# First router of an attention plus two-MoE kernel: the four feature chunks of the logits in four column strips of the array

## The chip, the cores and the metric

One NeuronCore of one Trainium2 chip runs the whole program. The metric is the device time of one execution in microseconds, as the median of several runs. In what follows PE is the matmul engine (TensorE), DVE the vector engine, ACT the scalar engine, POOL is GpSimd, and SP is the engine that only issues DMAs.

## The reference

Three stages follow one another. `q`, `k`, `v` have the shape 4 x 8 x 576 x 64. Everything is fp32.

```python
x = attention(q, k, v, M_prev, z_prev, beta)      # causal softmax mixed with a memory read; 2304 rows of 512
# first router and FFN: 8 experts, D=512, F=1024
do_compute = x @ w_skip > 0
logits = x[do_compute] @ w_gate
e_idx = argmax(logits); gate = softmax(logits)[e_idx]
x[do_compute] += gate * (relu(x @ w1[e_idx]) @ w2[e_idx])
# second router and FFN, on all rows
xn = x / (norm(x) + 1e-6);  en = expert_emb / (norm(expert_emb) + 1e-6)
logits = xn @ en.T / tau
out = gate2 * (relu(x @ w1'[e]) @ w2'[e])
```

## The kernel before

After attention all of x lies in SBUF as `x[128, J, 512]`, with J = 20 row tiles of 128 rows (KC = 4 feature chunks of 128, G = 5 groups of GT = 4 row tiles). The stage around the change is the **first router**, which stands between the last attention pair and the first FFN unit. Each engine has its own program in order, and they meet only at semaphores.

PE turns x, because the contraction must lie on the partitions. For each of the 20 steps m = (group g, chunk c), `turn_x(m)` (L1191) makes four 128x128 transposes into one of two PSUM banks `pT_ps`. ACT (even c, L691) and DVE (odd c, L905) copy the turned 128x512 block to `xTr` in SBUF. Then PE multiplies it (L1225): the stationary operand is `wr[:, c, :]`, with 17 columns (8 gate columns, the skip column, 8 expert embeddings for the second router), and the moving operand is the 512 turned rows. The four chunks of a group accumulate in PSUM. DVE copies the 17x512 result to `lgT` (L907), and `turn_columns(g)` (L1202) turns it back in four small transposes into `lg_ps`, where one column range per row tile collects the logits of all 20 tiles. PE runs one transpose step ahead of the matmul. At the end it makes `elen_ps`, the squared lengths of the embeddings (L1231), and turns the last group.

ACT also takes the squares of x for the norms of the second router: 20 times `Square` with `accum_out` into column E of `lg2` (L696), two behind each of its ten copies.

DVE then runs one chain, each step waiting for the one before: copies of the logits, mask, `lg2` (L910 to L915), maximum and one-hot (L931 to L940). PE ranks the rows by prefix counts (L1238 to L1242). DVE makes the table of unit ends `tab` (L950 to L958), the places `pos`, and the sorting tables `at_least`, `unit_hot`, `row_hot` (L972 to L985), which for both routers lie over `x`. So L969 and L970 wait until x has been stored and all squares are taken. PE sorts with 20 matmuls (L1248), and DVE writes `ids` and `gates` (L988, L989).

POOL waits for `lg2_made` and for all 20 squares (L562, L563), stores `lg2` to `lg_mid` with eight DMAs (L565, L567), waits for x and for these stores to have landed (L583, L584), waits for `ids_ready`, and only then issues `gather_rows`, the gather of the first unit's rows (L572). The first FFN unit starts from that gather. The scatter of updated rows into `lg_mid` (L617) comes later on the same queue.

Of the kernel before, what the change touches and what calls it, by code (L numbers as in the profile page):

```python
# [5 lines left out]
def attention_and_two_routed_ffns(  # L6
# [21 lines left out]
    ALU = mybir.AluOpType  # L28
    ACT = mybir.ActivationFunctionType
    X = mybir.AxisListType.X  # L30
# [3 lines left out]
    P = 128  # L34
# [3 lines left out]
    KC = C // P  # L38
# [34 lines left out]
    with ctx:  # L73
        def sb(name, shape, dt=fp32):
            return ctx.enter_context(nc.sbuf_tensor(name, shape, dt))
# [4 lines left out]
        def sem(name):  # L80
            return ctx.enter_context(nc.semaphore(name))
# [23 lines left out]
        for i in range(NT - 1):  # L105
# [22 lines left out]
        rev = sb("rev", [P, E])  # L128
        ones = sb("ones", [P, P])
        unit_row1 = sb("unit_row1", [P, MAXU + 1])  # L130
# [5 lines left out]
        EW = 2 * E + 1  # L136
        wr = sb("wr", [P, KC, EW])
        wr_emb = wr[:, :, E + 1:EW]
# [49 lines left out]
        t_flat = t_both[:, :, :, :, :].rearrange("p t i h d -> p (t i h d)")  # L188
        xTr = t_flat[:, 0:2 * C].rearrange("p (a c) -> p a c", a=2)
        lgT = pr[0:EW, 2 * C:4 * C].rearrange("p (a n) -> p a n", a=2)  # L190
        sq = pr[:, 0:C]
        yT = t_flat[:, 0:C].rearrange("p (c n) -> p c n", c=KC)
# [3 lines left out]
        over_x = x[:, :, :].rearrange("p j c -> p (j c)")  # L196
        row_hot = [over_x[:, 0:J * n].rearrange("p (j u) -> p j u", j=J) for n in UNIT]
        at_least = [over_x[:, J * n:J * (n + m + 1)].rearrange("p (j u) -> p j u", j=J) for n, m in zip(UNIT, MAXUS)]
        unit_hot = [over_x[:, J * (n + m + 1):J * (n + 4 * m + 1)].rearrange("p (j t u) -> p j t u", j=J, t=3)
                    for n, m in zip(UNIT, MAXUS)]  # L200

# [17 lines left out]
        G = J // GT  # L219
        lgT_ps = [pS[0:EW, 512 * n:512 * n + GT * P] for n in range(2)]  # L220
        lg_ps = pA[:, 0:J * EW].rearrange("p (j e) -> p j e", j=J)
        rank_ps = pB[:, 0:J * E].rearrange("p (j e) -> p j e", j=J)
# [50 lines left out]
        r_kept_act = sem("r_kept_act")  # L273
        r_kept_dve = sem("r_kept_dve")
        r_columns = sem("r_columns")
        r_columns_kept = sem("r_columns_kept")
        r_squared = sem("r_squared")
        r_logits = sem("r_logits")
        lg2_made = sem("lg2_made")
# [222 lines left out]
        def _(pool):  # L502
            chain = [0]

            def link(ins):
                chain[0] += 1
                ins.then_inc(pool_chain, 1)
                pool.wait_ge(pool_chain, chain[0])
# [16 lines left out]
            link(pool.memset(onesb[:, :], 1.0))  # L525
            link(pool.memset(ones[:, :], 1.0))
            link(pool.iota(token[:, :].rearrange("p (b i) -> p b i", b=B), [[S, B], [P, NT]], base=-int(FAR),
# [20 lines left out]
            for p in range(NP + 1):  # L548
# [78 lines left out]
        def _(act):  # L627
# [36 lines left out]
            for s in range(STEPS + 2):  # L664
# [16 lines left out]
                else:  # L681
                    nc.scalar.activation(probs[:, prob_at[i]:prob_at[i] + S].rearrange("p (a k) -> p a k", a=2),
                                         score_ps[s % 2][:, :, 0:HALFW], ACT.Exp, bias=nmax[:, p % 2, i, 0:1],
                                         accum_out=den[:, p % 2, i, 0:1]).then_inc(exped, 1)

            for l in range(2):
                if l == 0:
                    for m in range(0, G * KC, 2):

                        act.wait_ge(r_turned, m + 1)  # L690
                        nc.scalar.copy(xTr[:, 0, :], pT_ps[0][:, :]).then_inc(r_kept_act, 1)  # L691
                        for j in range(m, m + 2):

                            if j >= 1:
                                act.wait_ge(r_squared, j)
                            nc.scalar.activation(sq, x[:, j, :], ACT.Square, accum_out=lg2[:, j, E:E + 1]).then_inc(r_squared, 1)  # L696
# [56 lines left out]
        def _(dve):  # L753
# [140 lines left out]
            for l in range(2):  # L894
                if l == 0:
# [4 lines left out]
                    nc.vector.tensor_tensor(emb_sq[:, :, :], wr_emb, wr_emb, ALU.mult).then_inc(emb_squared, 1)  # L900
                    for g in range(G):
                        for c in range(1, KC, 2):

                            dve.wait_ge(r_turned, g * KC + c + 1)
                            nc.vector.tensor_copy(xTr[:, 1, :], pT_ps[1][:, 0:512]).then_inc(r_kept_dve, 1)  # L905
                        dve.wait_ge(r_columns, g + 1)
                        nc.vector.tensor_copy(lgT[:, g % 2, :], lgT_ps[g % 2]).then_inc(r_columns_kept, 1)  # L907

                    dve.wait_ge(r_logits, 1)
                    rlink(nc.vector.tensor_copy(lg[:, :, :], lg_ps[:, :, 0:E]))  # L910
                    rlink(nc.vector.tensor_scalar(tmpj[:, :], lg_ps[:, :, E], 0.0, None, ALU.is_gt))
                    rlink(nc.vector.tensor_tensor(mask[:, :], tmpj[:, :], valid[:, :], ALU.mult))
                    nc.vector.tensor_copy(lg2[:, :, 0:E], lg_ps[:, :, E + 1:EW]).then_inc(lg2_made, 1)
                    dve.wait_ge(emb_summed, 1)
# [60 lines left out]
                rlink(nc.vector.scalar_tensor_tensor(lo[:, :], hi[:, :], -float(UNIT[l]), pos[:, :], ALU.mult, ALU.add))  # L975
                rlink(nc.vector.tensor_tensor(unit_hot[l][:, :, 2, :], at_least[l][:, :, 0:MAXUS[l]], at_least[l][:, :, 1:MAXUS[l] + 1],
                                              ALU.subtract))
                for t, value in ((0, token), (1, ss)):
                    ins = nc.vector.tensor_tensor(unit_hot[l][:, :, t, :], unit_hot[l][:, :, 2, :],
                                                  value[:, :].unsqueeze(2).to_broadcast([P, J, MAXUS[l]]), ALU.mult)  # L980
# [72 lines left out]
        def _(pe):  # L1053
# [136 lines left out]

            def turn_x(m):  # L1191

                g, c = divmod(m, KC)
                if m >= 2:

                    pe.wait_ge(r_kept_dve if m % 2 else r_kept_act, m // 2)
                for t in range(GT):
                    last = nc.tensor.transpose(pT_ps[m % 2][:, t * P:(t + 1) * P], x[:, g * GT + t, c * P:(c + 1) * P],
                                               ident[:, :])
                last.then_inc(r_turned, 1)  # L1200

            def turn_columns(g):  # L1202

                pe.wait_ge(r_columns_kept, g + 1)
                for t in range(GT):
                    last = nc.tensor.transpose(lg_ps[:, g * GT + t, :], lgT[:, g % 2, t * P:(t + 1) * P],
                                               ident[0:EW, 0:EW])
                return last

# [7 lines left out]
            pe.wait_ge(emb_kept, 1)  # L1217
            for m in range(G * KC):
                g, c = divmod(m, KC)
                if m + 1 < G * KC:  # L1220
                    turn_x(m + 1)
                if g and c == 1:
                    turn_columns(g - 1)
                pe.wait_ge(r_kept_dve if m % 2 else r_kept_act, m // 2 + 1)
                last = nc.tensor.matmul(lgT_ps[g % 2], wr[:, c, :], xTr[:, m % 2, :], start=c == 0, stop=c == KC - 1)  # L1225
                if c == KC - 1:
                    last.then_inc(r_columns, 1)

            pe.wait_ge(emb_squared, 1)
            for c in range(KC):  # L1230
                last = nc.tensor.matmul(elen_ps, ones[:, :], emb_sq[:, c, :], start=c == 0, stop=c == KC - 1)  # L1231
            last.then_inc(emb_summed, 1)
            turn_columns(G - 1).then_inc(r_logits, 1)

# [142 lines left out]
```

## Time and profile before

| | |
|---|---|
| time before, median of 3 | 843.03 us (841.33 to 844.32) |
| profiled execution, its own time | 844.47 us |
| its span, first to last instruction | 842.7 us |
| mean granted TensorE clock | 0.927 |
| PE busy | 727.1 us (86%) |
| DVE / ACT / POOL busy | 262.4 / 261.1 / 139.0 us |
| first router, from PE's first transpose to the gather of the first unit | 260.1 to 319.9 us |

The page gives busy shares per engine and the chain that ended last; the timeline gives starts, durations and what an engine waited for. The record of a matmul covers its passage through the array, so matmuls overlap, and the distance of starts or the chain's figure tells what one costs. An fp32 matmul leaves two records, one for each of its two passes; a transpose leaves one. PEclk is the granted clock, in parts of 2.4 GHz.

### The profile page before, as it was taken

The numbers are of one execution on the slowest core, as the hardware profiler recorded it, in microseconds if no ns is written. First come the engines' busy times: TensorE is split into PE (matmuls) and PEld (weight loads), VectorE is DVE, ScalarE is ACT, GpSimd is POOL, SyncE is SP. The second block draws the span as 40 slices with busy tenths as digits, with TensorE's granted clock in tenths as the row PEclk, the third lists the DMA queues.
The fourth block names the chain that finished last, engine by engine and source line by source line (L and its number), as shares of the span: only waits on it lengthen the run. The fifth ranks groups of instructions, "written<-read, shape, count | busy, mean of one in ns | idle before, by whom it ended". The sixth has DMA issues, their size and how long they took to land.

```text
span 842.7 us, 13965 instructions
## 1 busy us (share of the span) xinstructions
PE 727.1 (86%) x5110; PEld 504.1 (60%) x5111; DVE 262.4 (31%) x684; ACT 261.1 (31%) x711; POOL 139.0 (16%) x144
## 2 busy tenths in 40 slices
PE   6999999999998927687876048999999999999994
PEld 3666666666663324454554046867777776868672
DVE  3677576776762370212112250100000000001010
ACT  4656556666564501222222201111111111111110
POOL 3122122211210020212122000111111111111110
PEclk9999999999998967988889557999999999999998
DMA  5245556466416000587824321111018751000100
GB/s 117 46 107 163 136 147 187 100 179 160 110 58 228 1 4 3 204 324 293 331 85 182 113 115 38 37 37 37 25 54 329 289 194 37 30 32 32 37 25 12
DMA packets 103434, 97.77 MB, mean 116 GB/s; under 512 B 71576, under 2 KB 76248, under 8 KB 103392
## 3 DMA queue, kind: packets, MB, share of 16 engines
q1 hardware_dynamic: 96640, 86.62, 32.2%
q0 software_dynamic: 5344, 10.55, 4.0%
q8 instruction: 26, 0.43, 0.2%
q10 hardware_dynamic: 1408, 0.04, 0.1%
q14 instruction: 16, 0.13, 0.0%
HBM read 89.78 MB, written 11.90 MB: 121 GB/s over the span
## 4 chain that ended last, share of the span: by engine, by line
PE 77%; DMA 7%; DVE 6%; SPq 4%; issue 4%; ACT 1%; POOLq 0%; POOL 0%; DVEq 0%
PE out_ps L1295 17%; PE pS L1282 14%; PE out_ps L1143 6%; PE out_ps L1326 5%; PE pS L1087 5%; PE ring L1282 5%; DMA probs<-x_mid,next_ids 4%; PE ring L1117 4%; PE pS L1225 2%; PE ring L1253 2%; DMA w<-in_k_dram 2%; PE ring L1069 2%; PE pS L1103 2%; PE ring L1154 2%; PE pS L1248 2%
## 5 line engine op out<-in xcount | busy, mean ns | idle before, releaser
L1295 PE MATMUL out_ps<-w,probs 128*128 128x512 f32 x352 | 154.7, 592 | 0.0
L1282 PEld LDWEIGHTS pS<-probs,w 128*128 128x128 f32 x1056 | 123.8, 195 | 11.5 <-issue 10.1
L1282 PE MATMUL pS<-probs,w 128*128 128x128 f32 x1056 | 124.0, 278 | 1.0 <-ACT probs L710 1.0
L1295 PEld LDWEIGHTS out_ps<-w,probs 128*128 128x128 f32 x352 | 65.2, 190 | 73.7 <-issue 73.7
L746 ACT ACTIVATE probs<-pS 128x256 f32<-128x256 f32 x66 | 25.3, 383 | 236.1 <-PE pS L1282 236.1
L652 ACT COPY pT<-ring 128x512 f32<-128x512 f32 (+3 forms) x128 | 59.7, 493 | 69.0 <-PE ring L1117 56.7
L1045 DVE TENSOR_SCALAR pT<-out_ps,this_gate 128x512 f32<-128x512 f32 x22 | 16.5, 750 | 191.1 <-PE out_ps L1295 191.1
L572 POOL DMA_INDIRECT probs<-x_mid,next_ids x34 | 34.1, 1002 | 223.3 <-PE ring L1253 131.5
L678 ACT ACTIVATE probs<-pS,nmax 128x128 f32<-128x128 f32 (+3 forms) x128 | 66.4, 528 | 2.3 <-DVE nmax L863 2.3
L863 DVE TENSOR_REDUCE nmax<-pS 128x2 f32<-128x256 f32 (+1 forms) x64 | 52.6, 821 | 41.0 <-PE pS L1091 41.0
L1143 PE MATMUL out_ps<-pT,w 128*64 128x128 f32 (+2 forms) x960 | 64.2, 265 | 0.8 <-DVE w L853 0.8
L1143 PEld LDWEIGHTS out_ps<-pT,w 128*64 128x64 f32 (+1 forms) x960 | 45.5, 136 | 15.8 <-issue 11.4
L1087 PE MATMUL pS<-w 64*128 64x128 f32 (+3 forms) x256 | 53.4, 495 | 0.7 <-DVE w L780 0.7
L1253 PE MATMUL ring<-ident,probs 128*128 128x128 f32 x136 | 23.1, 296 | 35.3 <-DMA probs<-x_mid,next_ids 26.5
L1117 PE MATMUL ring<-ident,probs 128*128 128x128 f32 x320 | 49.4, 276 | 1.9 <-DVE t_both L834 1.0
L577 POOL DMA_INDIRECT out_dram<-pT,this_ids x22 | 22.4, 1017 | 148.3 <-issue 121.6
L555 POOL TENSOR_SCALAR rphi<-w 128x576 f32<-128x576 f32 x16 | 26.3, 1645 | 118.7 <-DVE w L780 118.7
L710 ACT COPY probs<-ring 128x512 f32<-128x512 f32 (+1 forms) x34 | 17.5, 516 | 83.8 <-PE ring L1253 82.6
L1326 PE MATMUL out_ps<-w,probs 128*64 128x512 f32 x160 | 41.4, 664 | 2.0 <-ACT probs L736 1.2
L1282 PE MATMUL ring<-probs,w 128*128 128x128 f32 x352 | 42.9, 275 | 0.0
L1306 PE MATMUL pS<-w,probs 128*64 128x256 f32 x320 | 40.4, 404 | 1.3 <-ACT probs L710 1.3
L1282 PEld LDWEIGHTS ring<-probs,w 128*128 128x128 f32 x352 | 41.1, 192 | 0.0
(193 smaller groups left out, 833.1 us busy)
## 6 DMA issues: line engine op xcount, KB each, us to landing
w<-in_moe_w_dram SPq DMA_DIRECT2D x128, 512.0 KB, 6.8
w<-in_q_dram SPq DMA_DIRECT2D x32, 128.0 KB, 4.8
w<-in_k_dram SPq DMA_DIRECT2D x32, 128.0 KB, 4.0
w<-in_v_dram SPq DMA_DIRECT2D x32, 128.0 KB, 2.4
x_mid<-x SPq DMA_DIRECT2D x8, 512.0 KB, 3.3
probs<-x_mid,next_ids POOLq DMA_INDIRECT x34, 3.3
w<-in_q_dram SPq DMA_DIRECT2D x16, 32.0 KB, 4.6
w<-in_k_dram SPq DMA_DIRECT2D x16, 32.0 KB, 4.1
```

The costliest lines, as they stand in the source:

```text
L572: pool.indirect_dma_start(out=xrow[0:UNIT[l], :], out_offset=None, in_=x_mid[:, :], in_offset=bass.IndirectOffsetOnAxis(ap=which, axis=0), ...
L652: nc.scalar.copy(pT[0:r, (p * NT + i) % 2, at:at + width], bank("prob", p, (i, j))[0:r, 0:width]).then_inc(pkept, 1)
L678: nc.scalar.activation(probs[:, at:at + KW[i]], score_ps[s % 2][:, h, 0:KW[i]], ACT.Exp, bias=nmax[:, p % 2, i, h:h + 1], accum_out=den[:, ...
L863: nc.vector.tensor_reduce(nmax[:, p % 2, i, :], score_ps[s % 2][:, :, 0:KW[i]], X, ALU.max, negate=True).then_inc(maxed, 1)
L1087: nc.tensor.matmul(dst[:, h, 0:KW[i]], qT[p % 2][d, i * P:(i + 1) * P], kT[p % 2][d, 0:KW[i]], start=True, stop=False)
L1117: last = nc.tensor.transpose(dst[:, n * P:(n + 1) * P], probs[:, at:at + P], ident[:, :])
L1143: last = nc.tensor.matmul(dst, raw[p % 2][2][0:k, kb, d], src[0:k, at:at + n], start=kb == 0, stop=kb == i)
L1253: last = nc.tensor.transpose(xt_ps[:, c * U:(c + 1) * U], xrow[:, c * P:(c + 1) * P], ident[0:U, 0:U])
L1282: last = nc.tensor.matmul(h_ps[f // 2][:, f % 2 * U:(f % 2 + 1) * U], w1_sb[n][:, c, f * P:(f + 1) * P], xT[:, c, :], start=c == 0, stop=c ...
L1295: last = nc.tensor.matmul(y_ps[:, :], hT[:, f, :], w2_sb[n][:, f, :], start=f == 0, stop=f == FC - 1)
L1306: last = nc.tensor.matmul(h0_ps[g][a * M:(a + 1) * M, :], xT[:, c, 0:M], w1_sb[n][:, c, a * HF + g * HQ:a * HF + (g + 1) * HQ], start=c == ...
L1326: last = nc.tensor.matmul(y_ps[a * M:(a + 1) * M, :], hT0[:, f, a * M:(a + 1) * M], w2_sb[n][:, a * (FC // 2) + f, :], start=f == 0, stop= ...
```

## The change

PE now turns all four chunks of a group before it multiplies: `turn_x(g)` writes 16 transposes to four banks (three `ring` banks and `out_ps`), and `xTr` has room for two whole groups. The four matmuls of a group go to four column strips: the weights of a chunk are padded from 17 to 32 columns, chunk c writes PSUM partitions 32c to 32c+31, each with its own start and stop, with no accumulation over chunks. DVE copies 128x512 instead of 17x512. `turn_columns` turns it as four 128x128 transposes. A reduction on DVE (`fold_columns`) adds the four strips of each row tile. PE's order is `turn_x(g)`, `logits(g-1)`, `turn_columns(g-2)`.

The squares leave the copies. ACT takes four of them after the last `logits`, and 16 after its `Exp` of the softmax; their unused output goes to PSUM (`ring[1]`). The sorting tables of the first router move from `x` to other buffers, and the wait for stored x and taken squares moves from the first to the second router's tables. `ones` is now written behind the last attention pair, and `elen_ps` follows the last `turn_columns`.

```diff
-        wr = sb("wr", [P, KC, EW])
+        wr = sb("wr", [P, KC, P // KC])
...
+        xTr = [pr[:, 0:KC * C].rearrange("p (a c) -> p a c", a=KC), flat[:, 0:KC * C].rearrange("p (a c) -> p a c", a=KC)]
+        lgT = t_flat[:, 0:2 * C].rearrange("p (a n) -> p a n", a=2)
...
+        row_hot = [t_flat[:, 0:J * n0].rearrange("p (j u) -> p j u", j=J),
+                   over_x[:, 0:J * n1].rearrange("p (j u) -> p j u", j=J)]
...
+        xr_ps = ring + [out_ps]
+        sq = ring[1][:, 0:C]
+        lgT_ps = [pS[:, 512 * n:512 * n + GT * P] for n in range(2)]
+        lg_ps = pS[:, 1024:1024 + GT * P]
...
+            link(pool.memset(ones, 1.0))
             pool.iota(unit_row[0], [[UNIT[0], MAXUS[0] + 1]], base=0, channel_multiplier=0,
...
-                        for j in range(m, m + 2):
...
+                    for g in range(G):
+                        if g >= 2:
+                            act.wait_ge(r_columns, g - 1)
+                        for c in range(0, KC, 2):
+
+                            act.wait_ge(r_turned, g * KC + c + 1)
+                            nc.scalar.copy(xTr[g % 2][:, c, :], xr_ps[c][:, :]).then_inc(r_kept_act, 1)
+                    act.wait_ge(r_columns, G)
+                    square_rows(0, 4)
...
+                if l == 0:
+                    square_rows(4, J)
...
+                    def fold_columns(g):
+
+                        dve.wait_ge(r_columns_done, g + 1)
+                        nc.vector.tensor_reduce(lgr[:, g * GT:(g + 1) * GT, :],
+                                                lg_ps.rearrange("p (t c e) -> p t e c", t=GT, c=KC)[:, :, 0:EW, :],
+                                                X, ALU.add).then_inc(r_folded, 1)
+
+                    for g in range(G + 1):
+                        if g < G:
+                            if g >= 2:
+                                dve.wait_ge(r_columns, g - 1)
+                            for c in range(1, KC, 2):
+
+                                dve.wait_ge(r_turned, g * KC + c + 1)
+                                nc.vector.tensor_copy(xTr[g % 2][:, c, :], xr_ps[c][:, :]).then_inc(r_kept_dve, 1)
+                        if g >= 1:
+                            dve.wait_ge(r_columns, g)
+                            nc.vector.tensor_copy(lgT[:, (g - 1) % 2, :], lgT_ps[(g - 1) % 2]).then_inc(r_columns_kept, 1)
+                        if g >= 2:
+                            fold_columns(g - 2)
+                    fold_columns(G - 1)
...
-                if l == 0:
+                if l == 1:
 
                     dve.wait_ge(x_stored, X_STORES)
                     dve.wait_ge(r_squared, J)
...
+            def logits(g):
+
+                pe.wait_ge(r_kept_act, 2 * g + 2)
+                pe.wait_ge(r_kept_dve, 2 * g + 2)
+                if g >= 2:
+                    pe.wait_ge(r_columns_kept, g - 1)
+                W = P // KC
+                for c in range(KC):
+                    last = nc.tensor.matmul(lgT_ps[g % 2][c * W:(c + 1) * W, :], wr[:, c, :], xTr[g % 2][:, c, :],
+                                            start=True, stop=True)
+                last.then_inc(r_columns, 1)
+
+            def turn_columns(g):
+
+                pe.wait_ge(r_columns_kept, g + 1)
+                if g:
+                    pe.wait_ge(r_folded, g)
                 for t in range(GT):
...
+                    last = nc.tensor.transpose(lg_ps[:, t * P:(t + 1) * P], lgT[:, g % 2, t * P:(t + 1) * P], ident[:, :])
+                last.then_inc(r_columns_done, 1)
...
+            for g in range(1, G + 2):
+                if g < G:
+                    turn_x(g)
+                if g <= G:
+                    logits(g - 1)
+                if g >= 2:
+                    turn_columns(g - 2)
```

## Rows read from the trace of the kernel before

**Rows 1.** Chain that ended last, in order of time: start us, us, what.
```profile
260.21 1.90 PE ring L1198 x8
262.11 1.82 PE pS L1225 x2
...
286.16 0.59 PE ring L1198 x4
286.75 0.96 PE pS L1225 x2
...
291.40 0.35 PE out_ps L1206 x4
...
296.49 0.34 DVE lg L910
...
297.68 0.24 DVE lm L931
...
318.63 0.20 DVE ids L988
...
319.93 2.56 DMA probs<-x_mid,ids
```

**Rows 2.** PE's timeline: start us, us, engine, line, out<-in, shapes, count; one step.
```profile
276.48 0.27 PE L1198 MATMUL ring<-ident,x 128*128 128x128 f32 x1
276.69 1.03 PE L1225 MATMUL pS<-t_both,wr 128*17 128x512 f32 x2
277.65 0.66 PE L1198 MATMUL ring<-ident,x 128*128 128x128 f32 x4
```

**Rows 3.** PE's timeline in the first FFN, and ACT's first reader behind it.
```profile
333.39 0.65 PE L1326 MATMUL out_ps<-w,probs 128*64 128x512 f32 x2 [0.33 <-ACT probs L736]
...
333.39 3.65 PE L1326 MATMUL out_ps<-w,probs 128*64 128x512 f32 x16 [0.33 <-ACT probs L736]
...
337.08 0.58 ACT L740 COPY probs<-out_ps 64x512 f32<-64x512 f32 x1 [2.70 <-PE out_ps L1326]
```

**Rows 4.** Busy time by stretch: us, PE, PEld, DVE, ACT, POOL, PEclk, DMA share, GB/s.
```profile
262.70:266.10 3.40, 3.40 (x8) 0.85 (x6) 0.14 (x1) 1.64 (x5) 0.00 (x0) 0.50 0.95 349
266.10:269.50 3.40, 3.40 (x13) 1.06 (x12) 0.69 (x1) 1.64 (x6) 0.00 (x0) 1.00 1.03 406
508.50:511.90 3.40, 2.37 (x11) 1.98 (x10) 0.00 (x0) 0.58 (x1) 1.02 (x1) 0.50 0.16 25
```

**Rows 5.** PE's timeline near the start of the program, transposes on both sides.
```profile
14.76 1.92 PE L1069 MATMUL ring<-ident,w 128*128 128x128 f32 x8
...
18.57 0.50 PE L1117 MATMUL ring<-ident,probs 128*128 128x128 f32 x3
```

**Rows 6.** Timeline of DVE and ACT in the router: copies, the reduction nearest in size.
```profile
295.16 0.68 DVE L907 COPY probs<-pS 17x512 f32<-17x512 f32 x1 [1.13 <-PE pS L1225]
...
265.01 0.58 ACT L691 COPY t_both<-ring 128x512 f32<-128x512 f32 x1 [1.76 <-PE ring L1198]
...
303.35 0.45 DVE L953 TENSOR_REDUCE cnt<-probs 128x8 f32<-128x280 f32 x1
```

**Rows 7.** ACT's timeline: two squares of the twenty, and the softmax's Exp.
```profile
265.49 0.63 ACT L696 ACTIVATE probs<-x 128x512 f32<-128x512 f32 x1
266.02 0.19 ACT L696 ACTIVATION_READ_ACCUMULATOR probs<-x 128x1 f32 x1
266.25 0.63 ACT L696 ACTIVATE probs<-x 128x512 f32<-128x512 f32 x1
...
298.30 0.34 ACT L704 ACTIVATE rphi<-rphi 128x160 f32<-128x160 f32 x1 [4.90 <-DVE rphi L932]
```

**Rows 8.** POOL's timeline, first and last of eight stores, and the gather.
```profile
297.92 1.03 POOL L565 DMA_DIRECT2D lg_mid<-lg  x1 [38.22 <-DVE lg L913]
...
302.92 0.55 POOL L567 DMA_DIRECT2D lg_mid<-lg  x1
...
319.93 1.04 POOL L572 DMA_INDIRECT probs<-x_mid,ids  x1 [16.47 <-DVE probs L989]
```

**Rows 9.** Line 567 in the stretch of its last issue: time to landing.
```profile
DMA to landing us min/median/max: 5.2/5.2/5.2
```

More of the change, by code:

```diff
@@ L128, in attention_and_two_routed_ffns @@
         rev = sb("rev", [P, E])
-        ones = sb("ones", [P, P])
         unit_row1 = sb("unit_row1", [P, MAXU + 1])
@@ L188, in attention_and_two_routed_ffns @@
         t_flat = t_both[:, :, :, :, :].rearrange("p t i h d -> p (t i h d)")
-        xTr = t_flat[:, 0:2 * C].rearrange("p (a c) -> p a c", a=2)
-        lgT = pr[0:EW, 2 * C:4 * C].rearrange("p (a n) -> p a n", a=2)
-        sq = pr[:, 0:C]
+        xTr = [pr[:, 0:KC * C].rearrange("p (a c) -> p a c", a=KC), flat[:, 0:KC * C].rearrange("p (a c) -> p a c", a=KC)]
+        lgT = t_flat[:, 0:2 * C].rearrange("p (a n) -> p a n", a=2)
+        at1 = at0 + C + 2 * MAXUS[0] + 1
+        ones = pr[:, at1:at1 + P]
+        lgr = pr[:, at1 + P:at1 + P + J * EW].rearrange("p (j e) -> p j e", j=J)
         yT = t_flat[:, 0:C].rearrange("p (c n) -> p c n", c=KC)
@@ L196, in attention_and_two_routed_ffns @@
         over_x = x[:, :, :].rearrange("p j c -> p (j c)")
[L197 to L200, printed above, removed]
+        n0, m0 = UNIT[0], MAXUS[0]
+        n1, m1 = UNIT[1], MAXUS[1]
+        row_hot = [t_flat[:, 0:J * n0].rearrange("p (j u) -> p j u", j=J),
+                   over_x[:, 0:J * n1].rearrange("p (j u) -> p j u", j=J)]
+        at_least = [pr[:, 0:J * (m0 + 1)].rearrange("p (j u) -> p j u", j=J),
+                    over_x[:, J * n1:J * (n1 + m1 + 1)].rearrange("p (j u) -> p j u", j=J)]
+        in_unit = [pr[:, J * (m0 + 1):J * (2 * m0 + 1)].rearrange("p (j u) -> p j u", j=J),
+                   over_x[:, J * (n1 + m1 + 1):J * (n1 + 2 * m1 + 1)].rearrange("p (j u) -> p j u", j=J)]
+        unit_hot = [flat[:, 0:J * 2 * m0].rearrange("p (j t u) -> p j t u", j=J, t=2),
+                    over_x[:, J * (n1 + 2 * m1 + 1):J * (n1 + 4 * m1 + 1)].rearrange("p (j t u) -> p j t u", j=J, t=2)]
         pS = pb("pS", [P, 2048])
@@ L219, in attention_and_two_routed_ffns @@
         G = J // GT
-        lgT_ps = [pS[0:EW, 512 * n:512 * n + GT * P] for n in range(2)]
-        lg_ps = pA[:, 0:J * EW].rearrange("p (j e) -> p j e", j=J)
+        xr_ps = ring + [out_ps]
+        sq = ring[1][:, 0:C]
+        lgT_ps = [pS[:, 512 * n:512 * n + GT * P] for n in range(2)]
+        lg_ps = pS[:, 1024:1024 + GT * P]
         rank_ps = pB[:, 0:J * E].rearrange("p (j e) -> p j e", j=J)
@@ L274, in attention_and_two_routed_ffns @@
         r_kept_dve = sem("r_kept_dve")
+        r_folded = sem("r_folded")
         r_columns = sem("r_columns")
@@ L277, in attention_and_two_routed_ffns @@
         r_squared = sem("r_squared")
-        r_logits = sem("r_logits")
+        r_columns_done = sem("r_columns_done")
         lg2_made = sem("lg2_made")
@@ L525, in _ @@
             link(pool.memset(onesb[:, :], 1.0))
-            link(pool.memset(ones[:, :], 1.0))
+            link(pool.memset(wr[:, :, EW:P // KC], 0.0))
             link(pool.iota(token[:, :].rearrange("p (b i) -> p b i", b=B), [[S, B], [P, NT]], base=-int(FAR),
@@ L684, in _, with square_rows @@
                                          accum_out=den[:, p % 2, i, 0:1]).then_inc(exped, 1)
+            def square_rows(j0, j1):
+                for j in range(j0, j1):
+                    if j >= 1:
+                        act.wait_ge(r_squared, j)
+                    nc.scalar.activation(sq, x[:, j, :], ACT.Square, accum_out=lg2[:, j, E:E + 1]).then_inc(r_squared, 1)
             for l in range(2):
                 if l == 0:
-                    for m in range(0, G * KC, 2):
-                        act.wait_ge(r_turned, m + 1)
-                        nc.scalar.copy(xTr[:, 0, :], pT_ps[0][:, :]).then_inc(r_kept_act, 1)
-                        for j in range(m, m + 2):
-                            if j >= 1:
-                                act.wait_ge(r_squared, j)
-                            nc.scalar.activation(sq, x[:, j, :], ACT.Square, accum_out=lg2[:, j, E:E + 1]).then_inc(r_squared, 1)
+                    for g in range(G):
[6 more added lines that the diff above has]
+                    square_rows(0, 4)
                 else:
@@ L900, in _ @@
                     nc.vector.tensor_tensor(emb_sq[:, :, :], wr_emb, wr_emb, ALU.mult).then_inc(emb_squared, 1)
[L901 to L907, printed above, removed]
@@ L909, in _ @@
-                    dve.wait_ge(r_logits, 1)
-                    rlink(nc.vector.tensor_copy(lg[:, :, :], lg_ps[:, :, 0:E]))
-                    rlink(nc.vector.tensor_scalar(tmpj[:, :], lg_ps[:, :, E], 0.0, None, ALU.is_gt))
+                    def fold_columns(g):
[3 more added lines that the diff above has]
+                                                X, ALU.add).then_inc(r_folded, 1)
@@ L912, in _ @@
+                    fold_columns(G - 1)
+                    dve.wait_ge(r_folded, G)
+                    rlink(nc.vector.tensor_scalar(tmpj[:, :], lgr[:, :, E], 0.0, None, ALU.is_gt))
                     rlink(nc.vector.tensor_tensor(mask[:, :], tmpj[:, :], valid[:, :], ALU.mult))
-                    nc.vector.tensor_copy(lg2[:, :, 0:E], lg_ps[:, :, E + 1:EW]).then_inc(lg2_made, 1)
+                    rlink(nc.vector.tensor_copy(lg[:, :, :], lgr[:, :, 0:E]))
+                    nc.vector.tensor_copy(lg2[:, :, 0:E], lgr[:, :, E + 1:EW]).then_inc(lg2_made, 1)
@@ L1189, in _, with turn_x @@
                     values(*divmod(s - 3, NT))
[L1191 to L1200, printed above, removed]
+            def turn_x(g):
+                for c in range(KC):
+                    if g:
+                        pe.wait_ge(r_kept_dve if c % 2 else r_kept_act, 2 * (g - 1) + c // 2 + 1)
+                    for t in range(GT):
+                        last = nc.tensor.transpose(xr_ps[c][:, t * P:(t + 1) * P], x[:, g * GT + t, c * P:(c + 1) * P],
+                                                   ident[:, :])
+                    last.then_inc(r_turned, 1)
+            def logits(g):
[4 more added lines that the diff above has]
+                W = P // KC
+                for c in range(KC):
+                    last = nc.tensor.matmul(lgT_ps[g % 2][c * W:(c + 1) * W, :], wr[:, c, :], xTr[g % 2][:, c, :],
+                                            start=True, stop=True)
+                last.then_inc(r_columns, 1)
             def turn_columns(g):
                 pe.wait_ge(r_columns_kept, g + 1)
+                if g:
+                    pe.wait_ge(r_folded, g)
                 for t in range(GT):
-                    last = nc.tensor.transpose(lg_ps[:, g * GT + t, :], lgT[:, g % 2, t * P:(t + 1) * P],
-                                               ident[0:EW, 0:EW])
-                return last
+                    last = nc.tensor.transpose(lg_ps[:, t * P:(t + 1) * P], lgT[:, g % 2, t * P:(t + 1) * P], ident[:, :])
+                last.then_inc(r_columns_done, 1)
             pe.wait_ge(added, NP)
@@ L1217, in _ @@
             pe.wait_ge(emb_kept, 1)
[L1218 to L1227, printed above, removed]
+            for g in range(1, G + 2):
[5 more added lines that the diff above has]
+                    turn_columns(g - 2)
             pe.wait_ge(emb_squared, 1)
+            pe.wait_ge(tables_set, 1)
             for c in range(KC):
```

5 lines of the change are left out of this document (2 added, 3 removed).

## The prediction

> **What bounds the kernel now.** I read the chain of waits first. From 260.21 to 296.49 it is PE almost without a break: a steady step of one chunk is four transposes (0.59 us) and one logits matmul (0.96 us), and a group of four such steps with its turn back (0.35 us) takes 6.55 us [rows 1]. The reader should see that no copy and no wait stands between the PE rows: ACT and DVE are hidden, and PE's own work is the bound. From 296.49 to the gather at 319.93 the chain is DVE's, with PE's ranking and sorting inside it. The stage's end is that gather; all of the FFN work hangs on it. So I price the change as a shift of the gather, with everything behind it moved along.
>
> The timeline of PE splits the step. One record lasts 0.27 us, and three warm transposes in a row take 0.50 [rows 5], so one passes every (0.50 - 0.27)/2 = 0.11. A logits matmul is two passes 0.43 us apart (1.03 with the passage of the last). Each change between the 128-column form and the 17-column form costs about 0.1: from the last transpose at 276.48 to the matmul at 276.69 it is 0.21 instead of 0.11, and from there to the next transposes at 277.65 it is 0.96 instead of 0.86 [rows 2].
>
> **PE's part.** Removed are 4 x 0.96 of matmuls and eight changes of form a group. Added are four passes side by side, twice. The row that decides is the first FFN's second matmul, whose halves go to two column strips: 16 passes of 512 columns would take 16 x 0.43 = 6.9 us one after another, but their records span 3.65 us and the reader on ACT starts 3.69 us after the first; the first two passes start together at 333.39 [rows 3]. That is 8 slots of 0.43 for 16 passes: two strips overlap in full, in fp32. Four strips are not in the trace. The bounds: two slots for a group's eight passes (0.86 us) if four strips behave as two do, or all eight passes one after another (3.4 us, 3.84 with a change of form between chunks). I take two slots plus 0.1 for the staggered weight loads, since the nearest row shows full overlap.
>
> A group then costs 16 x 0.11 = 1.75 of transposes, 0.1 change, 0.96 logits, 0.1 change, and 4 x 0.11 = 0.44 for the turn back, now 128x128: 3.35 us instead of 6.55. DVE carries per group two copies of about 0.69, the copy of columns at 0.68 (its cost is by 512 elements, not by 17 partitions), and the fold of 272 elements, which I price at the 0.45 of a reduction of 280 [rows 6]: 2.5 us, under 3.35. ACT carries 2 x 0.58. Both stay hidden, DVE with 0.8 us a group to spare; it would become the bound if the fold took over 1.3 us.
>
> The start is cold: until 266.1 the granted clock is 0.50 (1.2 GHz) although PE is busy [rows 4], and eight transposes take 1.90 in the chain [rows 1], some 0.21 each and the passage of the last. Sixteen take 3.4: 260.2 to 263.6. The second group's run cold until 266.1 (about 12 of them) and then warm, done at 266.6. Logits(0) is dispatched by 267.7. Three full groups of 3.35 with a change of form lead to 277.8, and logits(4) is finished at L = 279.0. Before, the same event was the start of the copy at 295.16 [rows 6]. PE's part is worth **16.2 us**.
>
> **DVE's tail.** Before, from that copy to the maximum L931 took 297.68 - 295.16 = 2.5 us [rows 1]. Now: copy 0.7, the waiting fold of group 3 (0.5; the single `lg_ps` bank makes the last turn wait for it), the last turn 0.6 to 0.7, the fold 0.45, then the four small steps as before (1.2). That is 3.6: **1.1 us lost**. `elen_ps`, 1 us of PE, runs beside the small steps and costs nothing; if that cover were gone it would cost under 1 us. The memset of `ones` on POOL lies under PE's transposes. The DVE chain from the maximum to the gather, 319.93 - 297.68 = 22.25, has the same operations on other buffers. So by this path the gather is at L + 3.6 + 22.25 = L + 25.9 = 304.9.
>
> **The squares and what is late next.** They were worth nothing on ACT before, since PE was the bound. Moved, they stand ahead of POOL's stores. One square takes 0.76 from start to start [rows 7]. Four after L: done at L + 3.1. The softmax's Exp can start at L + 4.2 and takes 0.34. Sixteen more: 12.2, done at L + 16.8. POOL wakes 0.3 later, at L + 17.1. Before, the first store was issued at 297.92, the last at 302.92, landed 5.2 us later at 308.1: 10.2 us for the eight [rows 8, 9]. All have landed at L + 27.3. POOL's gather comes about 1.0 after what releases it (L988 and L989 end at about 318.93, gather at 319.93 [rows 1, 8]), so at **L + 28.2 = 307.2**, 2.3 us behind the DVE path. Behind POOL's wait for these stores stand its wait for `ids_ready`, the gather, and with it PE's first unit. What was an idle slack of 11.8 us (308.1 to 319.93) is used up. Squares written to PSUM instead of SBUF have no row here; ACT's copy to SBUF of the same size takes 0.58 [rows 6] against the square's 0.63, so I bound them at 0.70 to 0.82 each, which moves the gather by about 1 us either way, and take 0.76.
>
> **Sum.** 319.93 - 307.2 = 12.7 us. The waits that move to the second router's tables have been satisfied for 150 us by then and cost nothing. The profiled execution has 844.47 us, 842.7 of span and 1.8 around it, and lies 1.4 above the median; it goes to 831.8, the median from 843.03 to **830.3**. Later units go in and out of the low clock whatever I do; a shift may give or cost 1 to 1.5 us there.
>
> **Rivals.**
> *The squares stay hidden* (the squares run faster, or the stores land sooner than with POOL's backlog): the DVE path rules, gather at 304.9, 828.0 us. For it: the margin is only 2.3 us. Against it: the row of landings.
> *Passes in order.* If the array takes the two passes of one chunk before it looks at the next chunk, a chunk's first pass only overlaps the last pass of its neighbour: five slots instead of two, 3 x 0.43 x 5 = 6.4 us, 836.7; pairs of strips give three slots, 832.4. Against it: 16 passes in 8 slots rather than 9, and the common start [rows 3]. The Trainium skill ("TensorE: Matmul & The Clock Gate", Part 3) says that matmuls keep strict program order in start and end; where two passes stand behind one another in the queue, that rule is this rival.
> *The clock.* PE now begins with 32 transposes before its first matmul. If these do not raise the clock, it rises only about when the logits begin: the rest of group 1 and logits(0) run at 1.2 GHz, +1.4 us, 831.7; and if it stays at 1.2 GHz for the whole stage, each of the three full groups costs 3.0 more and the ends 2.9, together 12, and the gain is nearly gone: 842.4. Against it: the clock rose near 17 us, since eight transposes take 1.92 before it and three take 0.50 behind it, after a stretch that was more than half transposes, while at 508.5 to 511.9 PE was busy 2.37 of 3.4 us, half of it matmuls, and stayed at 0.50 [rows 4, 5]. The Trainium skill (same page, Part 4) says that transposes do not count as PE activity for the clock; by it the late rise would be the forecast. The rows of this case speak against it, so I leave it the smaller chance.
> *Slower: the strips run one after another.* Then the logits cost 4 x 0.96 a group, 2.9 more than I take, 14.4 over five groups: 844.7, slower by 1.7, with the tail of DVE and the stores paid for nothing. It decides from 0.96 + 12.7/5 = 3.5 us per group on. For it: there is no four-strip row; against it, rows 3. This is also the case that the change does not do what it says.
>
> **Chances.** Forecast (829.3 to 831.5) 0.42; squares hidden 0.15; three to five slots 0.18; late clock 0.12, low clock throughout 0.04; strips in sequence 0.04; something not seen 0.05. A measurement of this kernel tells about 0.3% (2.5 us) from no change. Faster by more: 0.90; within: 0.06; slower: 0.04. The range of 8 in 10 takes in the hidden squares with 1 us of luck and the five slots: 827.0 to 836.8.
>
> **What would show it.** Chain of the changed kernel: PE groups of 3.3 us; logits records of 8 passes in about 1 us (two slots) or 2.1 (five); the last copy of columns at 279; fold near 0.45; squares ending near 296; POOL's first store right behind them; the gather near 307 with POOL released by its own stores, not by DVE. If PE's copies or DVE's stand between groups, the hidden work was mispriced. A cold PE past 269 shows the clock rival. Wrong altogether if the FFN phase does not shift with the gather.

## The result, and the profile after

The changed kernel takes 830.29 us (median of 4 runs, 829.75 to 832.64) against 843.67 (4 runs) beside it: a ratio of 0.9847, interval 0.9822 to 0.9873, or 13.4 us less. The profiled execution has 829.75 us with a span of 828.0, against 844.47 and 842.7 before.

The chain of waits of the kernel after, in order of time (start, us, what), from PE's first transpose of x to the first unit's gather:

```profile
261.15 2.27 PE ring L1231 x12
...
266.46 0.99 PE pS L1243 x8
...
274.27 1.31 PE ring L1231 x12
275.58 0.44 PE out_ps L1231 x4
276.02 1.00 PE pS L1243 x8
277.01 0.59 PE pS L1253 x4
277.60 1.04 PE pS L1243 x8
...
278.66 0.69 DVE t_both L938
...
279.85 0.64 PE pS L1253 x4
...
280.51 0.45 DVE probs L924
...
282.01 0.24 DVE lm L965
...
294.17 0.48 ACT ring L702
...
295.52 1.03 POOL lg_mid L576
...
300.52 4.29 DMA lg_mid<-lg
...
305.76 2.51 DMA probs<-x_mid,ids
```

A group of PE is now 16 transposes (1.31 + 0.44), eight logits passes in 1.00 and the turn back in 0.59, 3.33 us where it took 6.55 [rows 1]. The chain leaves DVE at the softmax and goes through ACT's squares, POOL's stores and the landing of the last one to the gather. None of these three was on it before.

POOL's own rows of the kernel after, in the timeline, say who released whom:

```profile
295.52 1.03 POOL L576 DMA_DIRECT2D lg_mid<-lg  x1 [34.43 <-ACT ring L702]
...
300.52 0.55 POOL L578 DMA_DIRECT2D lg_mid<-lg  x1
305.76 1.04 POOL L583 DMA_INDIRECT probs<-x_mid,ids  x1 [4.69 <-DMA lg_mid<-lg]
```

In [rows 8] the same gather was released by DVE after 16.5 us of idling. DVE's `ids` are ready at 303.66 here; they would have given the gather about 1.1 us earlier, since it starts some 1.0 us behind its releaser (in the kernel before L989 ended at 318.93 and the gather started at 319.93).

For comparing runs I use two distances, free of where the attention happened to end in an execution. **PE's part** goes from the first transpose of x to the start of DVE's copy of the last group's columns. **The rest** goes from that copy to the gather.

| kernel | PE's part, us | the rest, us | median, us |
|---|---|---|---|
| before | 295.16 - 260.21 = 34.95 | 319.93 - 295.16 = 24.77 | 843.67 |
| after | 278.66 - 261.15 = 17.51 | 305.76 - 278.66 = 27.10 | 830.29 |

The starts are those of the chain. PE's part gave 17.4 and the rest took back 2.3: 15.1 us. The profiled execution after reached the router 0.9 us later than that of before (261.15 against 260.21) and was 0.5 shorter behind the gather (522.2 against 522.8), which makes the 14.7 of the spans.

### The profile page after: what moved, and what is told of

Same layout as the page of the kernel before. It is cut to its first block, busy times and chain, and to the rows that moved or that the text cites. A ratio compares the mean times of both kernels' runs of the same rounds, so it can differ in the third digit from the quotient of the medians.

```text
span 828.0 us, 13988 instructions
## 1 busy us (share of the span) xinstructions
PE 711.7 (86%) x5110; PEld 504.4 (61%) x5111; DVE 264.4 (32%) x689; ACT 262.5 (32%) x711; POOL 139.2 (17%) x145
## 4 chain that ended last, share of the span: by engine, by line
PE 75%; DMA 8%; DVE 5%; issue 4%; SPq 3%; ACT 2%; POOL 1%; POOLq 0%; DVEq 0%; ACTq 0%
PE out_ps L1338 18%; PE pS L1325 15%; PE out_ps L1177 6%; PE out_ps L1369 5%; PE pS L1121 5%; PE ring L1325 5%; PE ring L1151 4%; DMA probs<-x_mid,next_ids 4%; PE ring L1296 2%; DMA w<-in_k_dram 2%; PE pS L1137 2%; PE ring L1103 2%; PE ring L1188 2%; SPq L426 2%; PE pS L1125 1%
## 5 line engine op out<-in xcount | busy, mean ns | idle before, releaser
L1079 DVE TENSOR_SCALAR pT<-out_ps,this_gate 128x512 f32<-128x512 f32 x22 | 16.5, 751 | 189.9 <-PE out_ps L1338 189.9
L588 POOL DMA_INDIRECT out_dram<-pT,this_ids x22 | 22.4, 1018 | 148.6 <-issue 121.6
L1296 PEld LDWEIGHTS ring<-ident,probs 128*128 128x128 f32 x136 | 16.7, 151 | 40.5 <-DMA probs<-x_mid,next_ids 30.1
```

The lines of the kernel that those rows point to most:

```text
L1296: last = nc.tensor.transpose(xt_ps[:, c * U:(c + 1) * U], xrow[:, c * P:(c + 1) * P], ident[0:U, 0:U])
```

## The experiments

All times of kernels before stand beside those of the same chip. The chips differ by up to 1.4 us (843.7, 845.1, 844.7, 843.8), so I compare ratios between chips and medians within one.

### How many strips, and in what order

**e1_one_strip.** The chunks accumulate in one strip; the new order stays. The copy of columns, the turn back and the fold, now a plain copy, shrink to that strip.

```diff
-                    last = nc.tensor.matmul(lgT_ps[g % 2][c * W:(c + 1) * W, :], wr[:, c, :], xTr[g % 2][:, c, :],
-                                            start=True, stop=True)
+                    at = 0
+                    last = nc.tensor.matmul(lgT_ps[g % 2][at * W:(at + 1) * W, :], wr[:, c, :], xTr[g % 2][:, c, :],
+                                            start=c == 0, stop=c == KC - 1)
```

> The changed kernel with the four chunks accumulated in one strip again (partitions 0 to 31, start on the first chunk, stop on the last); the rest of the order is kept, and the fold becomes a plain copy. My theory, that the side-by-side passes carry the gain: a group's eight passes go one after another, 8 x 0.43 = 3.4 us instead of 1.0, so +2.4 us in each of five groups, about +12 us against the changed kernel (830.3), so 842 to 843, no faster than the kernel before. Rival, that the gain comes from turning four chunks in a row with fewer changes of form, and the strips add little: under 834.

**e2_two_alternating** and **e3_two_neighbours.** The same lines with two strips; the copy of columns, the turn back and the fold go over two.

```diff
+                    at = c % 2          # e2: start=c < 2, stop=c >= 2
...
+                    at = c // 2         # e3: start=c % 2 == 0, stop=c % 2 == 1
```

> Two strips instead of four: chunks 0 and 2 accumulate in strip 0, chunks 1 and 3 in strip 1, so neighbours in program order are in different strips. Each strip has four passes. If strips run independently: four slots of 0.43 a group, +0.85 in each of five groups, +4.3 us, 834.6. If a chunk's first pass only overlaps the last pass of its neighbour: five slots, +6.4, 836.7.

> Two strips, but chunks 0 and 1 accumulate in strip 0 and chunks 2 and 3 in strip 1, so neighbours in program order share a strip. Theory A, each strip has its own order and a later matmul can start past waiting ones of another strip: four slots a group as with alternating strips, 834.6. Theory B, matmuls start in program order and only neighbours in different strips overlap: seven to eight slots a group, +2.1 to +2.6 each, 841 to 843.

PE's timeline, the eight logits passes of one group each, of e1_one_strip:

```profile
271.15 3.62 PE L1243 MATMUL pS<-pT,wr 128*32 128x512 f32 x8
```

of e2_two_alternating:

```profile
275.63 1.91 PE L1244 MATMUL pS<-probs,wr 128*32 128x512 f32 x8
```

of e3_two_neighbours:

```profile
275.86 1.92 PE L1244 MATMUL pS<-probs,wr 128*32 128x512 f32 x8
```

and of the kernel after:

```profile
272.62 1.07 PE L1243 MATMUL pS<-probs,wr 128*32 128x512 f32 x8
```

| strips | eight passes, us | group, us | PE's part, us | median | before, same chip | ratio |
|---|---|---|---|---|---|---|
| 1 | 3.62 | 5.81 | 29.8 | 841.98 | 845.11 | 0.9979 (0.9953 to 1.0005) |
| 2, alternating | 1.91 | 4.13 | 22.6 | 832.97 | 845.11 | 0.9873 (0.9829 to 0.9918) |
| 2, neighbours | 1.92 | 4.13 | 22.4 | 832.74 | 845.11 | 0.9860 (0.9818 to 0.9902) |
| 4 | 1.07 | 3.33 | 17.5 | 830.29 | 843.67 | 0.9847 (0.9822 to 0.9873) |

The eight passes take eight, four and two slots of 0.43 us and the passage of the last one. One strip keeps 5.1 us of the gain in PE's part (34.95 to 29.8), the strips bring the other 12.3. Of the 5.1, 3.7 lie in the five groups (6.55 us [rows 1] to 5.81 each). That this is fewer changes of form, and the turn back no longer in the middle, is argued and was not run by itself. Most of what is left lies at the start, where the granted clock rose 3.2 us after PE's first transpose instead of 5.9. In the time, one strip is not distinguishable from the kernel before: its interval ends at 1.0005, and its rest is 26.1 us, also longer than before.

Two strips cost 0.80 us a group more than four, 4.0 of the 5.0 in PE's part; about 1 us of the 5.0 is the clock, which in e2 and e3 rose only 5.7 and 5.3 us after PE's start. The times do not tell two strips from four, since the intervals of the ratios overlap: the 834.6 expected came out as 833.0 and 832.7. It is the traces that show the step.

e3 speaks against theory B. Chunk 1 waits for its strip behind chunk 0, and had chunk 2 had to start behind both, seven slots or 3.0 us would be the least; it took four. The starts say the same. PE's timeline of e3_two_neighbours, first in a window that ends 0.02 us after the first start and then in one that ends 0.47 us after it, has two passes started, then four:

```profile
275.86 0.63 PE L1244 MATMUL pS<-probs,wr 128*32 128x512 f32 x2
...
275.86 1.06 PE L1244 MATMUL pS<-probs,wr 128*32 128x512 f32 x4
```

All four passes of chunks 0 and 1 share strip 0, and passes in one strip start 0.43 us apart, so of the two that start together one belongs to chunk 2 or 3. A matmul for a free strip passes one that waits for a busy strip. The Trainium skill ("TensorE: Matmul & The Clock Gate", Part 3) says that matmuls start and end in program order; for the passes of fp32 matmuls in different column strips e3's 1.92 us says otherwise, and the measurement decides.

### The squares, the stores and the gather

**e8_before_squares_moved.** The kernel before, with this part of the change alone: the squares move, and with them the first router's tables leave `x` (not among the lines below).

```diff
                         nc.scalar.copy(xTr[:, 0, :], pT_ps[0][:, :]).then_inc(r_kept_act, 1)
-                        for j in range(m, m + 2):
...
+                    act.wait_ge(r_columns, G)
+                    square_rows(0, 4)
...
                 nc.scalar.activation(le[:, :, :], lt[:, :, :], ACT.Exp).then_inc(r_exp[l], 1)
+                if l == 0:
+                    square_rows(4, J)
```

> The kernel before with only one part of the change: the squares leave the copies (four after the last logits, sixteen after the Exp, output to PSUM) and the first router's tables leave x. My theory, that the squares cost nothing in the router because PE is the bound there, and that moved they set the gather: squares end about 16 us after the last logits, the stores land 10 us later, and the gather comes 1 to 2 us later than before: 845, at best no gain. Rival, that the squares held up ACT's copies and so PE: several us faster than the kernel before.

It took 845.8 us against 845.11, ratio 1.0013 (0.9992 to 1.0034). PE's part is 296.68 - 262.12 = 34.6, as in the kernel before (34.95), so the squares never held it. The rest is 323.08 - 296.68 = 26.4 instead of 24.8. POOL's timeline of e8_before_squares_moved has the new wait:

```profile
312.71 1.03 POOL L571 DMA_DIRECT2D lg_mid<-lg  x1 [51.10 <-ACT ring L697]
...
323.08 1.04 POOL L578 DMA_INDIRECT probs<-x_mid,ids  x1 [4.83 <-DMA lg_mid<-lg]
```

This part of the change, alone, costs 1.6 us up to the gather and gives nothing; the time shows no difference that can be measured.

**e4_four_squares_twice.** The kernel after with four squares more, in the chain.

```diff
+                    for i in range(4):
+                        act.wait_ge(spare_taken if i else r_squared, i or 4)
+                        nc.scalar.activation(sq, x[:, i, :], ACT.Square, accum_out=spare[:, i:i + 1]).then_inc(spare_taken, 1)
                     square_rows(4, J)
```

> The changed kernel with four more squares (of row tiles 0 to 3, into a spare tile) between the Exp and the sixteen squares. My theory, that squares and stores hold the gather in the changed kernel: the gather comes 4 x 0.75 = 3.0 us later against the last logits (27.1 becomes 30.1), and the time goes from 830 to 833. Rival, that the stores are not what releases the gather: no change.

The rest is 307.62 - 277.71 = 29.9 (27.1 + 2.8), with the gather released by the stores. The four squares cost 2.8 of the 3.0 us expected: they are on the path at nearly full price. The time is 833.26 against 843.82, ratio 0.9874 (0.9844 to 0.9905).

**a_again** and **e5_squares_early.** The kernel after again, and with two squares behind each group's copies.

```diff
                             nc.scalar.copy(xTr[g % 2][:, c, :], xr_ps[c][:, :]).then_inc(r_kept_act, 1)
+                        square_rows(2 * g, 2 * g + 2, sq_early)
                     act.wait_ge(r_columns, G)
-                    square_rows(0, 4)
+                    square_rows(2 * G, 14, sq)
...
-                    square_rows(4, J)
+                    square_rows(14, J, sq)
```

> The changed kernel once more, as the base for the three below, on the same chip as they. 1.2 to 1.9% faster than the kernel before; gather of the first unit released by the landing of lg_mid<-lg, 27 us after the last logits.

> The changed kernel with two squares behind ACT's two copies of each group (output to SBUF), so that ten of the twenty are done before the last logits; four more after it and six after the Exp. My theory, that in the changed kernel the squares and the stores behind them hold the gather: the squares end 6 x 0.75 = 4.5 us earlier, the stores land before ids are ready, the gather is released by DVE, 1.0 to 1.2 us earlier against the last logits, and no more than that although the stores gain 4.5. ACT has 2 x 0.58 + 2 x 0.75 = 2.7 us of work in a group of 3.33, so PE's groups keep 3.33. Rival: ACT's squares hold up its copies, PE's groups grow, and nothing is won.

a_again took 829.6 us against 844.65, ratio 0.9811 (0.9783 to 0.9839), its rest again 305.31 - 278.21 = 27.10. e5 took 829.06, ratio 0.9812. POOL's timeline of e5_squares_early:

```profile
287.81 1.03 POOL L577 DMA_DIRECT2D lg_mid<-lg  x1 [27.91 <-ACT ring L703]
...
304.64 1.04 POOL L584 DMA_INDIRECT probs<-x_mid,ids  x1 [11.29 <-DVE probs L1025]
```

Counted from the last copy of columns, the stores start 7.5 us earlier than in a_again (9.32 instead of 16.85), and the gather only 0.95 (304.64 - 278.49 = 26.15). The expectation had 4.5 for the squares, a slip: ten squares fewer behind the `Exp`, not six, are 7.5 us. DVE's path is the next limit, at 26.15 where the prediction had worked out 25.9. PE's groups keep 3.33 us, so the ten squares beneath them cost the path nothing. The gain is a step in the trace; in the medians, 0.5 us, it is within the noise.

### A version that beats both

**e6_sort_in_strips** adds column strips to the sort, the longest piece of PE work behind the logits.

```diff
+                    if l == 0:
+                        last = nc.tensor.matmul(pC[j % 2 * UNIT[0]:(j % 2 + 1) * UNIT[0], 0:2 * MAXUS[0]], row_hot[l][:, j, :],
+                                                unit_hot[l][:, j, 0:2, :], start=j < 2, stop=j >= J - 2)
...
+                    act.wait_ge(sorted_[0], 1)
+                    nc.scalar.copy(sort_high, pC[UNIT[0]:P, 0:2 * MAXUS[0]]).then_inc(sort_moved, 1)
```

> As e5_squares_early, and the first router's sort, 20 matmuls of 64 columns in one half of the array (5.7 us cold), goes to two column strips: even row tiles to partitions 0 to 63, odd ones to 64 to 127; ACT copies the upper half down, and DVE adds. If strips overlap as in the logits, 5.7 becomes about 3, with 0.4 us for the copy: the gather 2 to 2.4 us earlier than in e5. If the weight loads of 64 columns (40 of them, 0.14 us apart) set the pace, the matmuls gain under 1 us and the copy eats half of it: 0 to 0.5 us.

PE's timeline of e5_squares_early, one strip:

```profile
297.41 5.91 PE L1293 MATMUL pS<-pT,t_both 128*64 128x90 f32 x40 [10.88 <-DVE t_both L1019]
```

and of e6_sort_in_strips, two, with ACT's copy behind it:

```profile
296.94 3.27 PE L1306 MATMUL pS<-pT,t_both 128*64 128x90 f32 x40 [10.89 <-DVE t_both L1024]
300.26 0.23 ACT L732 COPY sort_high<-pS 64x90 f32<-64x90 f32 x1 [13.55 <-PE pS L1306]
```

Forty passes, each with a weight load of 64 columns, go from 5.91 to 3.27 us, with a granted clock of 0.54 and 0.50. The records of the forty loads span 5.73 us in one strip and 2.99 in two, so the loads overlap too. The rest is 23.85 us (e5: 26.15), the time 826.91.

**e7_all_three** shortens DVE's tail: `to = ring[0] if g == G - 1 else lg_ps` for the last turn back, POOL makes the mask, ACT copies to `lg2`, and the maximum reads the folded sums. ACT also takes one square after the last logits instead of four, and nine instead of six behind the `Exp`.

> As e6_sort_in_strips, with a shorter tail of DVE behind the last logits: the last turn back goes to another PSUM bank and no longer waits for the fold of group 3 (0.45 us), POOL makes the mask, ACT copies the second router's products to lg2, and the copy of the logits is dropped, the maximum reading the folded sums (0.2 + 0.2 + 0.25 + 0.25 us on DVE). Sum 1.3 us on the path: the maximum comes 2.1 us after the last logits instead of 3.35, and the gather 1.3 us earlier than in e6. Rival: POOL's two small operations are late and the mask becomes the wait, gain under 0.8.

> The version with early squares, the sort in two strips and the short tail once more, as the base for the two below and against the changed kernel: 2.0 to 2.6% faster than the kernel before, gather 22.6 us after the last logits.

The rest is 300.90 - 278.26 = 22.64, 1.2 less than in e6. The gather is still released by DVE, and POOL's mask was early enough: it is done at 280.95, 2.7 us after the last copy of columns starts. The time is 825.39 against 844.65, ratio 0.9772 (0.9742 to 0.9801), and again 826.39 against 843.82, 0.9793 (0.9767 to 0.9819).

### The clock

**e9_busy_before_router** and **e10_busy_three_waits** give PE transposes of the identity while it waits.

```diff
+            def keep_busy(n):
+                for i in range(n):
+                    nc.tensor.transpose(out_ps[:, i % GT * P:(i % GT + 1) * P], ident[:, :], ident[:, :])
...
+            keep_busy(20)
             pe.wait_ge(added, NP)
...
+                if l == 0:
+                    keep_busy(70)        # e10: ahead of the sort
...
+                if l == 0:
+                    keep_busy(30)        # e10: ahead of the wait for the first unit's rows
```

> As e7_all_three, and PE makes 20 transposes of the identity into a free bank while it waits for the last pair of attention (its idle 2.6 us). If transposes hold the clock up, the router starts at 2.4 GHz: 16 to 25 transposes that took 0.21 now take 0.11, 1.7 to 2.8 us less in PE's part. If transposes do not count for the clock, it falls as before and nothing is won, and up to 1 us lost where the twenty take longer than the wait.

> As e9_busy_before_router, with such transposes also in PE's wait for the sorting tables (70 of them in 10.9 us) and behind the sort while the gather is under way (30 in 3.6 us). If they hold the clock up: the sort takes about 1.8 instead of 3.3, the first unit's turn and first matmuls run at 2.4 GHz (6.1 to 7.5 us become 4.3), together 3 us less than e9. If the clock falls all the same, the 30 take 6.4 instead of 3.3 and the first unit is 2 to 3 us late.

Busy time by stretch (us, then PE, PEld, DVE, ACT, POOL, PEclk, DMA share, GB/s) around the start of the router, of e7_all_three:

```profile
257.00:259.50 2.50, 0.77 (x5) 0.53 (x5) 0.89 (x2) 0.00 (x0) 0.73 (x1) 1.00 0.03 10
...
262.00:264.50 2.50, 2.50 (x15) 2.50 (x14) 0.84 (x2) 1.38 (x3) 0.00 (x0) 0.56 0.89 295
```

and of e9_busy_before_router:

```profile
257.00:259.50 2.50, 2.22 (x20) 2.22 (x21) 1.11 (x3) 0.00 (x0) 0.49 (x1) 1.00 0.03 10
...
262.00:264.50 2.50, 2.50 (x25) 2.44 (x23) 2.04 (x3) 2.18 (x7) 0.00 (x0) 1.00 1.03 324
```

With the twenty transposes the granted clock stays at 1.00 (2.4 GHz), and PE's part is 276.88 - 261.04 = 15.8 us, where e7_again has 278.52 - 261.09 = 17.4. The time is 823.98 against e7_again's 826.39; the ratios to the kernel before, 0.9756 (0.9729 to 0.9783) and 0.9793 (0.9767 to 0.9819), have intervals that overlap, so the 1.6 us of the trace are shown and the 2.4 of the medians are not clear of the noise.

The same view of e10_busy_three_waits, first the ranking and the beginning of the wait for the tables, then the sort:

```profile
281.90:285.30 3.40, 3.40 (x27) 3.40 (x25) 2.49 (x15) 3.26 (x9) 0.00 (x0) 0.51 0.00 0
...
293.00:296.00 3.00, 2.05 (x42) 1.91 (x43) 1.71 (x7) 0.23 (x1) 0.00 (x0) 1.00 0.00 0
```

and PE's timeline of it:

```profile
282.09 9.42 PE L1248 MATMUL out_ps<-ident 128*128 128x128 f32 x70
...
293.11 1.87 PE L1321 MATMUL pS<-pT,t_both 128*64 128x90 f32 x40 [1.60 <-DVE t_both L1031]
...
301.50 3.67 PE L1385 MATMUL pS<-w,probs 128*64 128x256 f32 x32 [1.69 <-issue]
```

The clock falls once behind the ranking, rises again while PE makes nothing but transposes, and stays up through the sort (1.87 us instead of 3.27) and the first unit's 32 passes (3.67 where e9 needs 5.70, and the kernel after 6.37 in the chain, from 310.76 to 317.13). The rest is 296.66 - 276.04 = 20.6 us, 2.0 less than in e9 (299.51 - 276.88 = 22.6). The time is **821.63 us** against 843.82, ratio 0.9732 (0.9704 to 0.9759): about 1% below the changed kernel too, and its interval is clear of those of the changed kernel (0.9822 to 0.9873, and 0.9783 to 0.9839 in a_again) and of e7_again.

## Why the prediction was right, and where its sizes were off

The forecast was 830.3, the median is 830.29. The mechanism held; that the two numbers agree so closely is luck. The shift of the gather was 2.4 us larger than the sum had it, and the median does not show it: the router began 0.9 us later in the profiled execution, the kernel before came out at 843.67 beside the changed one and not at 843.03, and the executions of one kernel scatter by 3 to 4 us. The profiled execution, forecast at 831.8, took 829.75.

- **Four strips behave as two** (two slots plus 0.1): 0.96 us forecast, 1.00 measured, against bounds of 0.86 and 3.84. The row of the two-strip matmul [rows 3] carried this, and e1 to e3 show that strips are what does it.
- **The group:** 3.35 forecast, 3.33 measured. ACT and DVE stayed hidden; the fold took 0.43 to 0.45.
- **The cold start was over-priced.** PE's part was forecast to end at 279.0 from a start at 260.2, 18.8 us; it took 17.5. The step that missed is that the clock would be low from PE's start and rise 5.9 us after it, as in the kernel before [rows 4]. It rose 3.9 us after PE's start, and it fell only 0.5 us after it: the low stretch was 3.4 us long instead of 5.9, and 2.5 us fewer at half the clock are the 1.3. The busy time by stretch of the kernel after:

```profile
261.00:262.00 1.00, 1.00 (x10) 0.98 (x9) 0.39 (x2) 0.22 (x1) 0.10 (x1) 0.82 0.36 125
...
261.70:265.10 3.40, 3.40 (x19) 3.40 (x17) 1.38 (x2) 1.17 (x2) 0.00 (x0) 0.51 1.00 318
265.10:268.50 3.40, 3.40 (x31) 2.40 (x30) 2.08 (x3) 1.53 (x3) 0.00 (x0) 1.00 1.00 371
```

  PE's first logits pass is at 266.39, so transposes alone had raised it. In e1 and e7_again the clock rose 3.2 and 3.3 us after PE's start, in a_again 4.2, in e8, e3 and e2 5.0 to 5.7. No run shows what sets this; the range should have allowed 1 to 2 us for it.
- **DVE's tail:** 3.6 forecast, 282.01 - 278.66 = 3.35 measured.
- **The squares and stores set the gather:** right in mechanism, shown by e4, e5 and e8. The distance was forecast at 28.2 and is 27.1. A square takes 0.75 (0.76 forecast); POOL woke 0.6 behind ACT, not 0.3; and the stores landed 9.3 us after the first issue, not 10.2, the last one 4.3 after its own issue where it was 5.2 [rows 9]. So 0.9 of the 1.1 lies in the stores. The margin over DVE's path was 1.1, not 2.3.
- **The sum:** 12.7 forecast, 15.1 measured from PE's start to the gather. Both misses, 1.3 in the cold start and 1.1 in the distance to the gather, went the same way. The medians fell by 13.4 on that chip, and the profiled executions by 14.7; on another chip (a_again) the medians fell by 15.1. The range of 827.0 to 836.8 reached far to the slow side, for rivals that all fell, and only 3.3 us to the fast side.
- **Rivals:** passes in order fell (two slots for eight passes in the kernel after, and e3), strips in sequence fell (the rows of the kernel after), hidden squares fell (the gather's releaser), and the clock rival fell: the clock rose at 265.1 behind transposes alone, PE held it with transposes in e9, and raised it with them in e10. The Trainium skill ("TensorE: Matmul & The Clock Gate", Part 4) says that a transpose does not count as PE-busy in the same way. The granted clock of 1.00 behind twenty of them, and the rise at 265.1, say that in this kernel they count, and the measurement decides.

What is not settled: when the clock falls and rises around the router's start, why last landings vary between 4.0 and 5.2 us from issue, what the changes of form cost in the kernel before, and what of the gain behind e9 in e10 comes from each of its two additions. None of these was run apart.

## What to carry to other kernels

Small stationary operands that accumulate over chunks were worth a column strip each here, with the sum left to another engine, because PE was the bound: the passes of different strips overlapped fully up to four, in fp32, with 32-column loads, and with two strips the order of neighbours made no difference. When a stage shrinks by more than ten microseconds, look at what else was hidden beneath it: here a side product (squares, stores) moved behind the shortened part became the releaser of the next stage, and putting half of it back under PE's work took it off the path. A wait of PE ahead of work on the critical path can be filled with transposes that compute nothing, to keep the clock up; three such fillings, of 2.6 to 11 us, brought 4.8 us here (826.39 to 821.63).

## What the runs showed that I had not expected

- Neighbours on the same strip cost nothing: 1.92 us for eight passes in either order.
- Weight loads of two strips overlap as well: the forty loads of the sort spanned 2.99 us instead of 5.73 at low clock, and its passes 3.27 instead of 5.91.
- Twenty transposes that compute nothing saved 1.6 us in the router; the medians differ by 2.4 (826.39 to 823.98), which is not clear of the noise. With a hundred more in two other waits the gain is clear of it.
